# Sums of x moved to GpSimd, row statistics by sums and squares, and three token tiles ahead of the second batch's features

**Trace summary.** How to read it: one execution, slowest core, us unless ns; L and a number is a source line. 1 busy time by engine, 2 the same in 40 slices (tenths; PEclk the granted TensorE clock), 3 DMA queues, 4 the chain that set the end, 5 groups by cost and what they waited for, 6 DMA issues and landing times.

```text
span 597.8 us, 8873 instructions
## 1 busy us (share of the span) xinstructions
PE 573.7 (96%) x3503; PEld 478.5 (80%) x3503; DVE 289.0 (48%) x586; ACT 197.5 (33%) x474; POOL 225.4 (38%) x248
## 2 busy tenths in 40 slices
PE   7999998999999999998897999999999999999996
PEld 4767777888888889887886888888888888888885
DVE  7999979977385645956545310132110133110112
ACT  6888955353143224221343432220111020111010
POOL 7999987543242320817346744501000001000001
PEclk9999999999999999998997999999999999999999
DMA  8998011311000020410012342101000001000001
GB/s 203 267 227 244 3 54 54 102 39 36 0 2 0 2 89 3 139 36 0 2 33 74 115 132 80 61 0 44 27 1 0 1 0 43 30 0 1 0 1 71
DMA packets 10057, 33.11 MB, mean 55 GB/s; under 512 B 1424, under 2 KB 2064, under 8 KB 10000
## 3 DMA queue, kind: packets, MB, share of 16 engines
q1 hardware_dynamic: 9216, 30.58, 18.1%
q0 software_dynamic: 480, 1.57, 0.7%
q10 hardware_dynamic: 320, 0.39, 0.2%
HBM read 29.39 MB, written 3.15 MB: 54 GB/s over the span
## 4 chain that ended last, share of the span: by engine, by line
PE 78%; DVE 14%; POOL 3%; issue 2%; DMA 1%; ACT 0%; ACTq 0%; POOLq 0%; DVEq 0%
PE banks L1091 76%; DVE e_sb L867 3%; DVE pt_own L895 2%; DVE pt_prev L896 1%; DVE x L910 1%; DVE fold_lo L981 1%; POOL x_lo L548 1%; PE banks L1270 1%; DVE x L906 1%; POOL x_f L560 1%; DMA stage<-dft_s 1%; DMA q_in<-qT 1%; PE banks L1179 1%; DVE x_lo L975 1%; POOL e_sb L527 0%
## 5 line engine op out<-in xcount | busy, mean ns | idle before, releaser
L1072 DVE SCALAR_TENSOR_TENSOR h_lo<-banks,h_hi 128x512 fp32r<-128x512 f32 x48 | 33.2, 691 | 197.8 <-ACT h_hi L839 197.8
L839 ACT ACTIVATE h_hi<-banks 128x512 fp32r<-128x512 f32 x48 | 28.7, 598 | 208.0 <-PE banks L1091 205.3
L657 POOL DMA_INDIRECT out<-u,token_of x6 | 6.1, 1009 | 199.9 <-DVE u L1084 199.6
L1091 PE MATMUL banks<-w_hi,h_hi 128*128 128x512 f32 x192 | 75.7, 394 | 0.0
L1091 PE MATMUL banks<-un_hi,w_hi 128*128 128x512 f32 x192 | 75.5, 393 | 0.0
L1091 PE MATMUL banks<-un_lo,w_hi 128*128 128x512 f32 x192 | 75.2, 392 | 0.0
L1091 PE MATMUL banks<-un_hi,w_lo 128*128 128x512 f32 x192 | 75.1, 391 | 0.0
L1091 PE MATMUL banks<-w_lo,h_hi 128*128 128x512 f32 x192 | 74.9, 390 | 0.0
L1091 PE MATMUL banks<-w_hi,h_lo 128*128 128x512 f32 x192 | 74.8, 390 | 0.0
L1091 PE MATMUL banks<-tok_hi,z_hi 128*128 128x512 f32 x192 | 50.3, 343 | 0.8 <-DVE z_lo L960 0.8
L324 POOL TENSOR_TENSOR w_lo<-stage_mlp,w_hi 128x512 fp32r<-128x512 f32 x32 | 40.8, 1295 | 26.3 <-ACT w_hi L310 26.3
(11 more groups left out here) (165 smaller groups left out, 1190.9 us busy)
## 6 DMA issues: line engine op xcount, KB each, us to landing
stage_mlp<-w SPq DMA_DIRECT2D x16, 512.0 KB, 3.4
v_sb<-v SPq DMA_DIRECT2D x8, 576.0 KB, 20.4
stage<-w_tok SPq DMA_DIRECT2D x6, 768.0 KB, 4.9
k_in<-kT SPq DMA_DIRECT2D x14, 198.0 KB, 14.6
q_in<-qT SPq DMA_DIRECT2D x14, 192.0 KB, 15.8
stage<-dft_s SPq DMA_DIRECT2D x3, 768.0 KB, 4.5
out<-u SPq DMA_DIRECT2D x5, 256.0 KB, 2.4
stage<-w_theta SPq DMA_DIRECT2D x2, 512.0 KB, 11.0
```

The lines of the kernel that those rows point to most:

```text
L657: nc.gpsimd.indirect_dma_start(rows, bass.IndirectOffsetOnAxis(ap=token_of[:, t // 2:t // 2 + 1], axis=0), u2[:, t], None).then_inc(o_scat ...
L839: nc.scalar.activation(h_hi[:, g % 3], bank[UP_BANK[g % 3]][:], ACT.Relu).then_inc(hhi_done, 1)
L1072: nc.vector.scalar_tensor_tensor(out=h_lo[:, g % 3], in0=bank[UP_BANK[g % 3]][:], scalar=0.0, in1=h_hi[:, g % 3].bitcast(F32), op0=ALU.max ...
L1091: return pe.matmul(o, lhsT, rhs, start=start, stop=stop, skip_group_check=True)
```

**Old kernel.**

- time, median of 3 runs: 599.19 us (597.41 to 603.48)
- profiled execution, its own time: 599.5 us
- its span in the trace: 597.8 us
- TensorE busy: 573.7 us (96%)
- VectorE busy: 289.0 us (48%)
- GpSimd busy: 225.4 us (38%)
- ScalarE busy: 197.5 us (33%)

**Task.**

```python
# first layer, x: (2, 768, 512)
theta = x @ w_theta
u = x + w_tok_r @ (x * cos(theta)) + w_tok_i @ (x * sin(theta))
x = u + relu(u @ w_ch)
# second layer
mixed = real(fft(fft(x, axis=1), axis=2))
u = x + mixed
mu = mean(u, axis=-1)
var = mean((u - mu) ** 2, axis=-1)
un = (u - mu) / sqrt(var + 1e-6)
out = u + relu(un @ w_ch1) @ w_ch2          # w_ch1: 512 x 2048, w_ch2: 2048 x 512
```

**Change tried.** The sum of hi and lo of each input tile is made by GpSimd into the tile's place (`sum_x`), and VectorE adds the product's positive part in one instruction. GpSimd's mirror copy of the table's lo part goes to ScalarE (`mirror_rest`), as does the copy of the two end columns of each fold. Three token tiles come ahead of the second batch's features, not two, and the waits between them are set anew. The row statistics are no longer made by VectorE's batch-norm instructions: the additions of `sum_rows` also give the row sums, and ScalarE sums the squares of the centred rows (`square_rows`). Row blocks are laid out anew (`slot`): block 0 holds token tiles 0 and 1 with their mirrors, block 1 the direct halves of tiles 2 to 5, block 2 their mirrors. Two, not four, parts of the second layer's weights are split ahead of it. Left out below are the places of the buffers, the semaphores' names, the order in which the output goes out, and the place of each tile (`channel_tile` gives what `ch_tile` worked out itself).

```diff
-        ORDER = ([("ch", 0), ("ch", 1), ("ch", 2), ("dft_d", 0), ("ch", 3), ("dft_s", 0), ("dft_s", 1), ("dft_d", 1)]
-                 + [("dft_s", t) for t in range(2, B * NH)])
+        ORDER = ([("ch", 0), ("ch", 1), ("ch", 2), ("dft_d", 0), ("ch", 3)]
+                 + [("dft_s", t) for t in range(NH)] + [("dft_d", 1)] + [("dft_s", t) for t in range(NH, B * NH)])
         PARTS = 2 * NH + 1
-        DOWN_ORDER = (0, 2, 1, 3)
-        AHEAD = 4
+        AHEAD = 2
         UP_BANK = (6, 4, 5)
-        UN_AFTER = {2: (0,), 3: (1,), 4: (2, 3)}
+        UN_AFTER = {3: (0, 1), 4: (2,), 5: (3,)}
         UN_NEXT = NF - TC
 
         def spec_part(b, i):
...
+        def slot(t, mirror):
+
+            return 2 * t + mirror if t < 2 else t + 2 + TC * mirror
+
...
-            pool.wait_ge(w_lo, first["dft_d"] + 1)
-            nc.gpsimd.tensor_copy(cd_lo[:, 2:4, :, 0:P], cd_lo[:, 0:2, :, 0:P])
-            nc.gpsimd.tensor_scalar(cd_lo[:, 2:4, :, P:HALF_D], cd_lo[:, 0:2, :, P:HALF_D].bitcast(F32), -1.0, None,
-                                    ALU.mult)
-            nc.gpsimd.tensor_copy(cd_lo[:, 2:4, 0, HALF_D:FREQ],
-                                  cd_lo[:, 0:2, 0, HALF_D:FREQ]).then_inc(cd_made, 1)
-            pool.wait_ge(cd_made, 1)
-            nc.gpsimd.memset(cd_lo[:, :, 1, 0:1].bitcast(F32), 0.0)
-            nc.gpsimd.memset(cd_hi[:, :, 1, 0:1].bitcast(F32), 0.0).then_inc(cd_made, 1)
+            def sum_x(i):
+
+                b, c, m, cols, y = channel_tile(i)
+                if i == 0:
+                    pool.wait_ge(mixed_mm, B * NS)
+                if b and c == 0:
+                    pool.wait_ge(ulo_done, U_PARTS + m + 1)
+                elif b:
+                    pool.wait_ge(ulo_done, 2 * U_PARTS)
+                nc.gpsimd.tensor_tensor(y, x_hi[b][:, m, cols].bitcast(F32), x_lo[b][:, m, cols].bitcast(F32),
+                                        ALU.add).then_inc(x_summed, 1)
 
             def fold(k):
...
                 pool.wait_ge(x2_done, b * 2 * ND + ND + m + 1)
                 if k >= 2:
                     pool.wait_ge(foldlo_done, k - 1)
-                else:
-                    pool.wait_ge(mixed_mm, B * NS)
                 left, right = x2[:, b, m, S - 2:HALF_S - 1:-1], x2[:, b, m, HALF_S - 1:0:-1]
                 to = fold_f[:, k % 2]
                 nc.gpsimd.tensor_tensor(to[:, 0, 1:HALF_S], left, right, ALU.add)
-                nc.gpsimd.tensor_tensor(to[:, 1, 1:HALF_S], left, right, ALU.subtract)
-                nc.gpsimd.tensor_copy(to[:, :, 0], x2[:, b, m, ::1 - S]).then_inc(fold_done, 1)
+                nc.gpsimd.tensor_tensor(to[:, 1, 1:HALF_S], left, right, ALU.subtract).then_inc(fold_done, 1)
 
             def mixed_rows(t):
...
-            for k in range(B * ND):
+            for i in range(2 * ND):
+                sum_x(i)
+            pool.wait_ge(cd_made, 1)
+            nc.gpsimd.memset(cd_lo[:, :, 1, 0:1].bitcast(F32), 0.0)
+            nc.gpsimd.memset(cd_hi[:, :, 1, 0:1].bitcast(F32), 0.0).then_inc(cd_made, 1)
+            for m in range(ND):
+                sum_x(2 * ND + m)
+            for k in range(ND):
+                fold(k)
+            for m in range(ND):
+                sum_x(3 * ND + m)
+            for k in range(ND, B * ND):
                 fold(k)
             for t in range(B * NH):
                 mixed_rows(t)
-                if t == 2:
-                    pool.wait_ge(d_mm, B * PARTS)
-                if t >= 2:
-                    split_mlp(pool, t - 2)
+                if t >= B * NH - AHEAD:
+                    split_mlp(pool, t - B * NH + AHEAD)
             pool.wait_ge(s_mm, B * NH)
             pool.wait_ge(u2_done, B * T_B)
+            pool.wait_ge(d_mm, B * PARTS)
             for f in range(AHEAD, NF):
                 split_mlp(pool, f)
...
+            def mirror_rest():
+
+                act.wait_ge(w_lo, first["dft_d"] + 1)
+                nc.scalar.copy(cd_lo[:, 2:4, :, 0:P], cd_lo[:, 0:2, :, 0:P].bitcast(F32))
+                nc.scalar.mul(cd_lo[:, 2:4, :, P:HALF_D], cd_lo[:, 0:2, :, P:HALF_D].bitcast(F32), -1.0)
+                nc.scalar.copy(cd_lo[:, 2:4, 0, HALF_D:FREQ],
+                               cd_lo[:, 0:2, 0, HALF_D:FREQ].bitcast(F32)).then_inc(cd_made, 1)
+
             def round_fold(k):
                 b, m = k // ND, k % ND
+                act.wait_ge(x2_done, b * 2 * ND + ND + m + 1)
+                if k >= 2:
+                    act.wait_ge(foldlo_done, k - 1)
+                nc.scalar.copy(fold_f[:, k % 2, :, 0], x2[:, b, m, ::1 - S]).then_inc(ends_copied, 1)
+                act.wait_ge(ends_copied, k + 1)
                 act.wait_ge(fold_done, k + 1)
                 nc.scalar.copy(fold_hi[b][:, :, m], fold_f[:, k % 2]).then_inc(foldhi_done, 1)
...
             def copy_parts(t):
                 b, m = t // NH, t % NH
                 act.wait_ge(c_mm, t + 1)
-                if t == 0:
-                    act.wait_ge(x2_done, B * 2 * ND)
                 if t >= 2:
                     act.wait_ge(mixed_done, t - 1)
...
+            def square_rows(t):
+
+                act.wait_ge(mean_done, t + 1)
+                for mirror in range(2):
+                    n = slot(t, mirror)
+                    act.wait_ge(stats_done, 2 * t + mirror)
+                    nc.scalar.activation(square[:], u2[:, n], ACT.Square, bias=less_mean[:, n:n + 1],
+                                         accum_out=squares[:, n:n + 1]).then_inc(stats_done, 1)
+
             def deviation(c):
-                act.wait_ge(stats_done, TC * (c + 1))
-                nc.scalar.activation(std[:, c * TC:(c + 1) * TC], meanvar[:, c * TC:(c + 1) * TC, 1],
-                                     ACT.Sqrt, bias=1e-6).then_inc(std_done, 1)
...
                         split_hi(act, first["dft_s"] + 1)
+                        mirror_rest()
                         round_fold(0)
                         round_fold(1)
                     elif n == 2:
...
-                        for m in range(ND):
+                        for m in range(ND - 1):
                             round_fold(ND + m)
                 elif kind == "dft_d":
                     for i in range(PARTS):
                         round_spec(n, i)
                         if n and i == 2:
+                            square_rows(2)
+                        if n and i == 3:
                             deviation(0)
                 else:
                     copy_parts(n)
-                    if n >= 2:
-                        split_hi(act, first["mlp"] + n - 2)
+                    if n == 0:
+                        round_fold(2 * ND - 1)
+                    if n in (1, 2) or n > NH:
+                        square_rows(n - 1)
+                    if n >= B * NH - AHEAD:
+                        split_hi(act, first["mlp"] + n - B * NH + AHEAD)
                     for m in UN_AFTER.get(n, ()):
                         round_un(0, m)
 
+            square_rows(B * NH - 1)
...
             def ch_tile(i):
 
-                b, c, m = i // (2 * ND), i // ND % 2, i % ND
-                cols = slice(c * HALF_S, (c + 1) * HALF_S)
+                _, _, _, _, y = channel_tile(i)
                 dve.wait_ge(ch_mm, i + 1)
-                y = x2[:, b, m, 0:HALF_S] if c else x2[:, b, m, S - 1:HALF_S - 1:-1]
+                dve.wait_ge(x_summed, i + 1)
                 nc.vector.scalar_tensor_tensor(out=y, in0=bank[6 + i % 2][:, 0:HALF_S], scalar=0.0,
-                                               in1=x_hi[b][:, m, cols].bitcast(F32), op0=ALU.max,
-                                               op1=ALU.add).then_inc(ch_relu, 1)
-                dve.wait_ge(ch_relu, i + 1)
-                nc.vector.tensor_tensor(y, y, x_lo[b][:, m, cols].bitcast(F32), ALU.add).then_inc(x2_done, 1)
+                                               in1=y, op0=ALU.max, op1=ALU.add).then_inc(x2_done, 1)
...
+            def add_rows(rows, n, x, mx):
+
+                return nc.vector.tensor_tensor_reduce(
+                    out=u2[rows, n], in0=x[rows], in1=mx, scale=1.0, scalar=0.0, op0=ALU.add, op1=ALU.add,
+                    accum_out=u_sum[rows, n:n + 1])
+
             def sum_rows(t):
 
                 b, m = t // NH, t % NH
-                mx = mixed[:, t % 2]
+                mx, every = mixed[:, t % 2], slice(0, P)
                 dve.wait_ge(mixed_done, t + 1)
                 dve.wait_ge(x2_turned, t + 1)
-                nc.vector.tensor_tensor(u2[:, 2 * t + 1], mirror_bank(t)[:], mx[:, D:0:-1], ALU.add).then_inc(u2_done, 1)
-                last = nc.vector.tensor_tensor(u2[:, 2 * t], direct_bank(t)[:], mx[:, 0:D], ALU.add)
+                add_rows(every, slot(t, 1), mirror_bank(t), mx[:, D:0:-1]).then_inc(u2_done, 1)
+                last = add_rows(every, slot(t, 0), direct_bank(t), mx[:, 0:D])
                 if m == 0:
                     last.then_inc(row_done, 1)
                     dve.wait_ge(zero_done, b + 1)
```

(90 more changed lines are left out.)

**Effect.** Run time went up by 3.1%.

The changed kernel takes 618.86 us (median of 4 runs, 616.73 to 622.53) against 600.81 us for the kernel before (median of 4 runs, three of them those of the table ahead). The ratio is 1.031, with a 95% interval of 1.0232 to 1.0388. The profiled execution took 619.45 us; its span is 617.5 us against 597.8 us.

What follows compares the result with a forecast made beforehand. TensorE was taken to bound the stretch, standing only where another engine's result is late. Some 13 us removed against about 15 us added gave 600.5 us, range 595 to 605.5.

Steps and rivals of the forecast that it cites:

- the sum: Whole forecast up to the first up-projection: 13 us removed, about 15 us added.
- The early stand: Channel product: eighth tile waits behind the first fold's remainder; TensorE stands 4 us, then runs slowly, about 2 us more.
- The stand before the first up-projection: First block's last tile finished only behind the sixth token tile's additions: some 4 us, then low clock, 3 us more.
- the charge for waits: TensorE's waits ahead of the first up-projection: old ones counted as removed, new stands of 4, twice 1.3 and 4 us added.
- some 13 us as removed: Waits at product tiles, transposes, corrected row and last normalised tiles, with the low clock behind two of them, all gone.
- 9.7 us of old waits: TensorE's stands before the change: 2.2 us product tiles, 2.6 us transposes, 1.6 us corrected row, 3.3 us last normalised tiles.
- some 4 us of low clock behind them: Granted clock of 0.75 and 0.50 behind two of the old waits, costing about 4 us, counted as removed.
- about 15 us as added: New stands in the channel product, around the third tile and before the first up-projection, with slow running after the long ones.
- 5 us of low clock: Slow running added: about 2 us after the channel product's stand, 3 us from the first up-projection's start.
- the wait for a normalised tile: TensorE's old wait for the last normalised tiles, 3.3 us, counted as removed.
- the short waits from the third to the fourth token tile: Two new TensorE waits around the third tile, some 1.3 us each.
- The strongest other side: GpSimd's sums and folds keep ahead of TensorE, no early stand: 593 us; faster by over 1% was given 0.13.

**Why the prediction was wrong.**

The forecast was no change, 600.5 us within 595 to 605.5 us; the changed kernel took 618.86 us, 3.1% more than the kernel before. Of the loss, 9.6 us lie behind the first up-projection, where the forecast had put nothing, and 8.4 us between the channel product and there, where it had put 2 us.

**The largest single cause was not in the sum at all: only two of the second layer's weight parts are split ahead, not four.** This is the first step that failed: the sum ended at the first up-projection and put all behind it at nothing, without a reason; the text ahead of it, too, set the end of the changed steps there, at 325.74 us, though the weight parts are made beyond it. But the write of block 1's first normalised remainder (the lo part) waits for all sixteen weight parts, since it goes where they are staged, and with two ahead the last part comes late. VectorE stands 8.43 us for it, TensorE 5.16 us and then runs at a granted clock of 0.50; an earlier wait of 1.7 us for a weight part comes on top. From the first up-projection to the end the changed kernel takes 281.65 us against 272.06 us before. With the third and fourth part rounded before the up-projections it took 272.04 us there and 609.53 us in all, and the kernel before with two parts ahead and nothing else changed took 611.94 us, with the same two stands. About 9.5 us of the loss are shown to be this. The diff named it, in one constant, and it needed to be followed to who waits for the last part.

**The early stand was foreseen and came.** The forecast said that GpSimd's sums would wait for ScalarE's table copy, that the first fold would start near 249 us, not 242 us, and that TensorE would stand 4 us in the channel product and then run slowly. The fold started at 251.02 us and the stand was 4.25 us, with a granted clock of 0.50 behind it. With the folds put ahead of that wait the stand was 0.60 us, the stretch up to the first up-projection 6.4 us shorter and the time 613.28 us.

**The stand before the first up-projection came as foreseen**, 4.67 us where some 4 us were forecast: VectorE makes the remainder of block 0's fourth row tile behind the sixth token tile's additions. With that tile turned one token tile earlier the up-projections began 3.85 us sooner and the kernel took 615.34 us; 2.2 us of this went back behind them, in a longer wait for a weight part and a lower clock after it.

**The step that failed ahead of the first up-projection was the charge for waits.** The forecast took some 13 us as removed, 9.7 us of old waits and some 4 us of low clock behind them, and about 15 us as added: waits of 4, twice 1.3 and 4 us, 10.6 us together, and 5 us of low clock. The changed kernel's waits from the first channel product to there are 15.4 us. Of the 4.8 us that are missing, about 1.9 us are the wait for a normalised tile, which was counted as gone and is still there; 1.0 us is a second wait in the channel product, which no term had; 0.9 us are the two long stands, somewhat longer than forecast; and 0.9 us the short waits from the third to the fourth token tile, 3.5 us (2.1, 0.5 and 0.9) where 2.6 us were forecast. The clock was off by less. TensorE's busy time in the stretch rose from 86.06 to 88.67 us; measured against the 83.74 us of the kernel with all three stands taken out, whose mean granted clock was 0.98, the low clock cost an estimated 2.3 us before the change and 4.9 us after it, where 4 and 5 us were forecast. What causes the short waits is read from the trace alone; no run took them out.

**The strongest other side was set on the wrong side.** It was a faster kernel at 593 us, if GpSimd kept ahead and the early stand did not appear; the forecast less its own 6 us for that stand would be 594.5 us. With the folds put ahead the stand all but disappeared, and the kernel took 613.28 us. Even with all three stands taken out it took 601.36 us (ratio 1.0031, interval 1.0003 to 1.0059): in the execution that was profiled, the stretch before the up-projections was 3.4 us shorter than before the change, but 4.05 us of waits for the second and third weight part followed it. VectorE's saving, 65.0 to 50.1 us of work in that stretch, is real, but the changed kernel's stretch is 8.4 us longer all the same.

That one blocked instruction holds all behind it is what these stands have in common. In the early stand TensorE had finished the channel product's eighth tile by 252.0 us, when its stand began, and VectorE's short addition to it still ran only at 255.65 us, behind the fold's remainder that VectorE was waiting to make. The Trainium skill says it on the page "PSUM — Partial Sum Buffer", in the section "Engine vs sequencer instructions": the queues of ScalarE, VectorE and GpSimd are strictly first in, first out. The trace agrees, with these 3.65 us.

**What to carry to other kernels.**

When a change lowers how far something is prepared ahead, look for who waits for the last piece, not only for the first: here a buffer that shares its place with the staging area turned two parts less into 9.5 us, most of them some 75 us behind the first up-projection. When work is moved to an engine that has slack, write down its queue in order and find the first instruction in it that waits for another engine; everything behind that wait inherits it. When waits are counted as removed, check each for whether it only moves: two of the four here came back, 2.1 and 1.9 us. Price the slow clock behind a wait as a range: taking out the early stand gave back 2.4 us of TensorE's busy time in its stretch, taking out the late one gave back none.

**What the runs showed of the hardware.**

Three of VectorE's instructions with both inputs in SBUF became much longer while GpSimd made its sums. They make a table's lo part. Before the change, with GpSimd idle:

```profile
236.59 1.36 DVE L330 TENSOR_TENSOR cd_lo<-stage,cd_hi 128x512 fp32r<-128x512 f32 x3
```

The same three instructions after the change, with the sums running, and the product's addition just ahead of them, which has one input in PSUM:

```profile
236.65 0.55 DVE L949 SCALAR_TENSOR_TENSOR x<-banks,x 128x384 f32<-128x384 f32 x1
237.43 3.35 DVE L332 TENSOR_TENSOR cd_lo<-stage,cd_hi 128x512 fp32r<-128x512 f32 x3 [0.23 <-ACT cd_hi L312]
```

They took 3.35 us, not 1.36 us, and TensorE's wait of 1.04 us at 241.30 us follows; the addition with a PSUM input took 0.55 us, as before the change. The Trainium skill has this on the page "SBUF — State Buffer", section "Who interferes with whom": a VectorE instruction with two SBUF inputs contends with a GpSimd instruction that reads SBUF, one with at most one does not, outside what the page calls 2-port perf modes. The trace agrees on both as far as GpSimd's sums go. Not every GpSimd instruction makes VectorE's longer, though: in the kernel before, GpSimd's multiply of a table by -1, which has one input, took 1.80 us from 238.61 us on, and a VectorE addition with two SBUF inputs beside it took 0.56 us, no longer than with GpSimd idle (0.56 us at 236.11 us):

```profile
239.54 0.56 DVE L910 TENSOR_TENSOR x<-x,x_lo 128x384 f32<-128x384 f32 x1
```

Beside one of GpSimd's folds, which have two inputs, such an addition took 1.00 us (at 246.48 us). Moving sums to GpSimd was thus not free even where GpSimd was idle.

The clock behind a stand is not the same each time. A stand of 2.13 us of TensorE, before the third token tile, comes in two kernels: the changed kernel with GpSimd's folds put ahead of its wait for the table, and the one in which, besides, ScalarE rounds four weight parts ahead and block 0's fourth row tile is turned earlier. The windows behind it (length; busy time of TensorE, its weight loads, VectorE, ScalarE and GpSimd, with their instructions; granted clock, DMA share, GB/s), first the former:

```profile
290.00:295.00 5.00, 4.91 (x20) 4.46 (x21) 2.04 (x8) 1.88 (x5) 0.69 (x2) 0.50 0.01 2
```

and the latter:

```profile
287.00:292.00 5.00, 4.92 (x39) 4.66 (x40) 2.03 (x8) 3.03 (x8) 1.26 (x3) 1.00 0.00 2
```

In the first TensorE ran at 1.2 GHz (0.50) and issued 20 matmuls, in the second at 2.4 GHz (1.00) and issued 39; ahead of the stand it was busy at a granted 1.00 in both. What a stand costs beyond its own length can therefore not be read from its length alone; what decides it stays open here.
